# Attention of a three-stage kernel regrouped by pairs of heads, with unnormalised probabilities and outputs scaled at the end

### What is the reference?

```python
def _attn_ref(q, k, v):                      # q, k, v: 4 x 8 heads x 576 x 64
    scores = (1.0 / np.sqrt(D)) * np.matmul(q, k.transpose(0, 1, 3, 2))
    mask = block_i >= block_j                # blocks of 64 positions
    scores = np.where(mask, scores, -1000000000.0)
    scores = scores - np.max(scores, axis=-1, keepdims=True)
    attn = np.exp(scores)
    attn = attn / (np.sum(attn, axis=-1, keepdims=True) + 1e-09)
    return np.matmul(attn, v)

def reference(...):
    x = attn_out.transpose(0, 2, 1, 3).reshape(B * S, H * D)
    x = _moe_ref(x, w_in, w_out, g_ln)       # one dense feed-forward layer
    return _moe2_ref(x, w_gate, w_output_gate, w1, w2)   # eight experts, one per token
```

### What does the change do?

Attention goes by pairs of heads. The scores of a pair are cut into six units: L0 and L1 (queries 384 to 511 of head 0 or 1, 512 keys), M0 and M1 (queries 256 to 383 with 384 keys, and queries 0 to 127 with 128 keys), C (queries 128 to 255 of both heads, 256 keys each) and D (queries 512 to 575 of both heads, one on each half of the partitions, 576 keys). Probabilities are not multiplied by the inverse row sums. Instead the inverses of a pair are spread by a GpSimd copy and five transposes, and VectorE multiplies the pair's output in xT by them, in the course of the next pair. Products with the values skip keys that a query tile doesn't have. GpSimd makes the high part of v too. Weights of the next stage come in chunks of 256 KB into two buffers, where w_out came in one transfer of 2 MB.

```diff
--- before.py
+++ after.py
-KINDS = "ABCD"
-QUERY_TILES = {"A": (0, 1), "B": (2,), "C": (3,), "D": (4,)}
-SPLIT = 2 * P
-EARLY = MASK_BLOCK
+UNITS = ("L0", "M0", "D", "C", "L1", "M1")
+PARTS = {"L0": ((0, 3, 0),), "L1": ((1, 3, 0),), "M0": ((0, 2, 0), (0, 0, 3 * P)), "M1": ((1, 2, 0), (1, 0, 3 * P)),
+         "C": ((0, 1, 0), (1, 1, 2 * P))}
+PT_STEP = SEQ - P
+PT = (KT - 1) * PT_STEP + SEQ
+LOW = 2 * P
...
-        v_raw = sb("v_raw", [P, 2 * KT * HD], F32)
+        v_raw = sb("v_raw", [P, 2, KT * HD], F32)
         q_st = sb("q_st", [P, 2, 2, SEQ], F32R)
         k_hi = sb("k_hi", [P, 2, 2, SEQ], F32R)
         k_lo = sb("k_lo", [P, 2, 2, SEQ], F32R)
-        v_hi = sb("v_hi", [P, 2, 2, KT, HD], F32R)
-        v_lo = sb("v_lo", [P, 2, 2, KT, HD], F32R)
-        prob = {x: sb(f"prob_{x}", [P, 2, w], F32)
-                for x, w in zip(KINDS, (2 * keys_of(0), keys_of(2), keys_of(3), SEQ))}
-        pt_hi = sb("pt_hi", [P, KT, SEQ], F32R)
-        pt_lo = sb("pt_lo", [P, KT, SEQ], F32R)
-        w_raw = sb("w_raw", [P, FC, D], F32)
+        v_hi = sb("v_hi", [P, 2, KT, HD], F32R)
+        v_lo = sb("v_lo", [P, 2, KT, HD], F32R)
+        prob = {u: sb(f"prob_{u}", [P, SEQ if u == "D" else 512], F32) for u in UNITS}
+        pt_hi = sb("pt_hi", [P, 2, PT], F32R)
+        pt_lo = sb("pt_lo", [P, 2, PT], F32R)
+        w_raw = sb("w_raw", [P, 2, D], F32)
...
+        s_bank = {"L0": 0, "M0": 1, "D": 2, "C": 0, "L1": 1, "M1": 2}
+        score = {u: s_ps[:, 512 * s_bank[u]:512 * s_bank[u] + (SEQ if u == "D" else 512)] for u in UNITS}
+        d_tail = s_ps[0:HD, 3 * 512 + HD:3 * 512 + HD + P]
+        inv_tail = s_ps[:, 3 * 512 + 3 * HD:3 * 512 + 3 * HD + P]
+        t_place = {"L0": 0, "M0": 1, "D": 2, "C": 3, "B": 4, "L1": 5, "M1": 6}
...
+            load_heads(k_raw, kT, 0, k_in)
+            load_heads(q_raw, qT, 0, q_in)
+            load_v(0, 0)
+            load_v(1, 0)
+            load_w(0, 0)
+            load_w(1, 1)
+            sp.dma_start(g_col[:, :], g_ln).then_inc(g_in, 16)
+            sp.wait_ge(k_split, 1)
+            load_heads(k_raw, kT, 1, k_in)
+            sp.wait_ge(q_split, 1)
+            load_heads(q_raw, qT, 1, q_in)
...
+            def split_v(h, i):
+                if not is_first(i):
+                    pool.wait_ge(pv_lo[h], i)
+                wait_alone(pool, v_in[h], 16 * (i + 1), walked)
+                raw = v_raw[:, h, :].rearrange("p (j d) -> p j d", j=KT)
+                g.tensor_copy(v_hi[:, h], raw).then_inc(v_high, 1)
+                pool.wait_ge(v_high, 2 * i + h + 1)
+                g.tensor_tensor(v_lo[:, h], raw, v_hi[:, h].bitcast(F32), ALU.subtract).then_inc(v_split[h], 1)
...
+            def widen(p, b):
+                if not is_first(p):
+                    pool.wait_ge(spread, p)
+                wait_alone(pool, inverted, p + 1, walked)
+                g.tensor_copy(inv_wide[:, :, :], row_inv[:, b, 0:8].unsqueeze(2).broadcast_to([P, 8, HD])).then_inc(widened, 1)
...
-            def normalise_c(n, m):
-                act.wait_ge(inverted, 2 * n + 2)
-                nc.scalar.mul(prob["C"][:, m % 2, :], prob["C"][:, m % 2, :], row_inv[:, m % 2, 3:4]).then_inc(normed["C"], 1)
...
+            def exps(u, p, b):
+                if not has(p):
+                    return
+                act.wait_ge(maxed[u], p + 1)
+                parts = [(None, 4, 0)] if u == "D" else PARTS[u]
+                for h, i, c0 in parts:
+                    c = column(h, i)
+                    w = min(P * (i + 1), SEQ)
+                    done = nc.scalar.activation(prob[u][:, c0:c0 + w], score[u][:, c0:c0 + w], ACT.Exp,
+                                                bias=neg_max[:, b, c:c + 1], accum_out=row_sum[:, b, c:c + 1])
+                done.then_inc(exped[u], 1)
...
+            def pair(p, b, c=None):
+                back = not is_first(p)
+                if back:
+                    high("M1", p - 1, 1 - b)
+                exps("M0", p, b)
+                if back:
+                    copy_hi(0, p - 1)
+                high("L0", p, b)
+                exps("D", p, b)
+                if back:
+                    copy_lo(0, p - 1)
+                high("M0", p, b)
+                exps("C", p, b)
+                if c is not None:
+                    scale_weights(p, b, c)
+                high("D", p, b)
+                exps("L1", p, b)
+                if back:
+                    copy_hi(1, p - 1)
+                high("C", p, b)
+                exps("M1", p, b)
+                if back:
+                    copy_lo(1, p - 1)
+                high("L1", p, b)
+                exps("L0", p + 1, 1 - b)
+                if has(p + 2):
+                    high_k(p + 2, b)
...
-            def normalise(m, x):
-                r = rows[x]
-                tiles = QUERY_TILES[x]
-                w = score[x].shape[1] // len(tiles)
-                for a, i in enumerate(tiles):
-                    p = prob[x][0:r, m % 2, a * w:(a + 1) * w]
-                    done = nc.vector.tensor_scalar(p, p, row_inv[0:r, m % 2, i:i + 1], None, ALU.mult)
-                done.then_inc(normed[x], 1)
...
+            def invert(p, b):
+                for u in UNITS:
+                    dve.wait_ge(exped[u], p + 1)
+                v.tensor_scalar(row_inv[:, b], row_sum[:, b], EPS, None, ALU.add).then_inc(eps_added, 1)
+                dve.wait_ge(eps_added, p + 1)
+                v.reciprocal(row_inv[:, b], row_inv[:, b]).then_inc(inverted, 1)
+            def scale_out(p, b):
+                dve.wait_ge(spread, p + 1)
+                dve.wait_ge(lo_copied, 2 * p + 2)
+                dve.wait_ge(hi_copied, 2 * p + 2)
+                x = xT[:, bass.ds(p * SEQ, 4 * P)]
+                v.tensor_tensor(x, t_bank("B", 1 - b), x, ALU.mult)
+                for h in (0, 1):
+                    x = xT[HD * h:HD * h + HD, bass.ds(p * SEQ + 4 * P, HD)]
+                    done = v.tensor_tensor(x, inv_tail[HD * h:HD * h + HD, HD * h:HD * h + HD], x, ALU.mult)
+                done.then_inc(out_scaled, 1)
...
+            def pair(p, b, weights):
+                back = not is_first(p)
+                row_max("D", p, b)
+                if has(p + 1):
+                    scale_q(p + 1)
+                if back:
+                    low("M1", p - 1, 1 - b)
+                row_max("C", p, b)
+                if has(p + 1):
+                    high_q(p + 1, 1 - b)
+                if back:
+                    invert(p - 1, 1 - b)
+                low("L0", p, b)
+                row_max("L1", p, b)
+                low("M0", p, b)
+                high_weights(*weights)
+                row_max("M1", p, b)
+                low("D", p, b)
+                row_max("L0", p + 1, 1 - b)
+                low("C", p, b)
+                if back:
+                    scale_out(p - 1, 1 - b)
+                row_max("M0", p + 1, 1 - b)
+                low("L1", p, b)
...
+            before = {"L0": "C", "M0": "L1", "D": "M1", "C": "L0", "L1": "M0", "M1": "D"}
+            t_before = {"L0": ("L1", 1), "M0": ("M1", 1), "D": ("L0", 0), "C": ("M0", 0), "L1": ("C", 0)}
+            def score_unit(u, p, b):
+                if not has(p):
+                    return
+                if u == "L0":
+                    pe.wait_ge(q_split, p + 1)
+                    pe.wait_ge(k_split, p + 1)
+                if u in ("C", "L1", "M1"):
+                    pe.wait_ge(exped[before[u]], p + 1)
+                elif not is_first(p):
+                    pe.wait_ge(exped[before[u]], p)
+                if u == "D":
+                    if not is_first(p):
+                        pe.wait_ge(lo_ready["D"], p)
+                        if not (type(p) is int and p == 1):
+                            pe.wait_ge(out_scaled, p - 1)
+                    for c0, c1 in ((0, 512), (512, SEQ)):
+                        for h, q0, m in ((1, SEQ - P, P), (0, SEQ - HD, HD)):
+                            lhs = q_st[:, b, h, q0:SEQ]
+                            t.matmul(score["D"][0:m, c0:c1], lhs, k_hi[:, b, h, c0:c1], start=True, stop=False)
+                            done = t.matmul(score["D"][0:m, c0:c1], lhs, k_lo[:, b, h, c0:c1], start=False, stop=True)
+                else:
+                    for h, i, c0 in PARTS[u]:
+                        w = P * (i + 1)
+                        lhs = q_st[:, b, h, P * i:P * (i + 1)]
+                        t.matmul(score[u][:, c0:c0 + w], lhs, k_hi[:, b, h, 0:w], start=True, stop=False)
+                        t.matmul(score[u][:, c0:c0 + w], lhs, k_lo[:, b, h, 0:w], start=False, stop=False)
+                        done = t.matmul(score[u][:, c0 + w - MASK_BLOCK:c0 + w], half_sel[:, :], mask_diag[:, :],
+                                        start=False, stop=True)
+                done.then_inc(scores[u], 1)
...
+            def turn(u, p, b):
+                pe.wait_ge(exped[u], p + 1)
+                if u == "M1":
```

(239 more changed lines are left out.)

343 lines of the change are left out of this document (105 added, 238 removed).

### Where does the old version spend its time?

The page is one execution under the profiler, slowest core; times in us unless marked ns, Lnnn a source line. Parts: engine busy times, 40 slices in busy tenths (PEclk is TensorE's granted clock), DMA queues, the critical chain, the costliest instruction groups (busy, mean ns, idle before and its releaser), DMA issues. The chain is left out here.

```text
span 869.1 us, 15848 instructions
## 1 busy us (share of the span) xinstructions
PE 769.3 (89%) x4233; PEld 609.1 (70%) x4234; DVE 537.9 (62%) x1317; ACT 427.3 (49%) x886; POOL 229.9 (26%) x178
## 2 busy tenths in 40 slices
PE   2699999999999789999999998459999999999981
PEld 1467667666667568888888886348888878888871
DVE  3889999999998266766667666545151156153313
ACT  1698888888887222332332343035252255355325
POOL 2345545554552322223222143000010010010002
PEclk9599999999999899999999999669999999999996
DMA  7333533523520003000000003374371138261600
GB/s 228 89 83 90 144 94 96 136 70 88 121 70 1 11 4 108 27 12 24 12 24 24 13 31 115 122 252 164 107 243 50 37 99 300 89 231 61 225 21 8
DMA packets 30643, 80.97 MB, mean 93 GB/s; under 512 B 4416, under 2 KB 4416, under 8 KB 30464
## 3 DMA queue, kind: packets, MB, share of 16 engines
q1 hardware_dynamic: 26496, 69.58, 26.9%
q0 software_dynamic: 3520, 9.74, 2.9%
q10 hardware_dynamic: 576, 1.06, 0.3%
HBM read 68.51 MB, written 13.69 MB: 95 GB/s over the span
## 5 line engine op out<-in xcount | busy, mean ns | idle before, releaser
L1262 POOL DMA_INDIRECT out<-moe_y,moe_token x25 | 28.9, 1156 | 279.1 <-ACT moe_y L1291 279.1
L1348 DVE TENSOR_TENSOR moe_ht_lo<-moe_ht_ps,moe_ht_hi 128x1024 fp32r<-128x1024 f32 x25 | 30.6, 1223 | 88.8 <-ACT moe_ht_hi L1285 88.8
L362 DVE TENSOR_TENSOR att_pt_lo<-att_t_ps,att_pt_hi 128x512 fp32r<-128x512 f32 (+2 forms) x128 | 73.7, 598 | 8.3 <-ACT att_pt_hi L258 8.0
L1428 PE MATMUL moe_h_ps<-w_hi,moe_x_hi 128*128 x168 | 69.9, 416 | 4.3 <-DVE moe_x_lo L1344 2.2
L258 ACT CAST att_pt_hi<-att_t_ps 128x512 fp32r<-128x512 f32 (+2 forms) x128 | 60.2, 523 | 23.3 <-PE att_t_ps L480 22.8
L1459 PE MATMUL moe_y_ps<-w_hi,moe_ht_hi 128*128 x168 | 68.9, 410 | 2.2 <-DVE moe_ht_lo L1348 2.2
L1428 PE MATMUL moe_h_ps<-w_lo,moe_x_hi 128*128 x168 | 67.9, 404 | 0.0
L1428 PE MATMUL moe_h_ps<-w_hi,moe_x_lo 128*128 x168 | 67.6, 403 | 0.0
L1459 PE MATMUL moe_y_ps<-w_lo,moe_ht_hi 128*128 x168 | 67.0, 399 | 0.0
L1459 PE MATMUL moe_y_ps<-w_hi,moe_ht_lo 128*128 x168 | 66.8, 398 | 0.0
L1359 DVE TENSOR_TENSOR w_lo<-w_raw,w_hi 128x1024 f32 x48 | 55.6, 1220 | 13.9 <-ACT w_hi L1302 13.6
(11 more groups left out here) (251 smaller groups left out, 2149.0 us busy)
## 6 DMA issues: line engine op xcount, KB each, us to landing
w_raw<-in_w SPq DMA_DIRECT2D x64, 512.0 KB, 5.9
att_q_raw<-in_qT SPq DMA_DIRECT2D x32, 288.0 KB, 4.2
att_k_raw<-in_kT SPq DMA_DIRECT2D x32, 288.0 KB, 5.6
moe_x_row<-routed SPq DMA_DIRECT2D x25, 258.0 KB, 3.2
att_v_raw<-in_v SPq DMA_DIRECT2D x16, 320.0 KB, 3.4
att_w_raw<-in_w_out SPq DMA_DIRECT2D x1, 2048.0 KB, 10.2
att_w_raw<-in_w_in SPq DMA_DIRECT2D x8, 256.0 KB, 3.1
routed<-ffn_padding SPq DMA_DIRECT2D x4, 258.0 KB, 3.8
```

Source lines behind the costliest of these rows:

```text
L362: nc.vector.tensor_tensor(pt_cols(pt_lo, x), t_out(x), pt_cols(pt_hi, x).bitcast(F32), ALU.subtract).then_inc(pt_lo_ready[x], 1)
L1262: g.indirect_dma_start(out, bass.IndirectOffsetOnAxis(ap=token[:, k:k + 1], axis=0), y[:, k % 2], None, bounds_check=TOKENS - 1, oob_is_er ...
L1348: v.tensor_tensor(ht_lo[:, :], ht_ps[:, :], ht_hi[:, :].bitcast(F32), ALU.subtract).then_inc(ht_lo_ready, 1)
L1428: done = t.matmul(h_ps[:, n * 512:(n + 1) * 512], xs[:, b, k * P:(k + 1) * P], ws[:, bass.ds(par, 1), k, n * 512:(n + 1) * 512], start=(k ...
```

### How long did it take before?

| | before |
|---|---|
| median of three runs | 868.96 us |
| the profiled execution, its own time | 871.39 us |
| its span | 869.1 us |
| busy of the span: TensorE / weight loads | 769.3 us (89%) / 609.1 us (70%) |
| busy of the span: VectorE, ScalarE, GpSimd | 537.9, 427.3, 229.9 us (62%, 49%, 26%) |
| mean granted TensorE clock | 0.953 |

### Did it help?

Change in run time: -4.1%.

| | before | after |
|---|---|---|
| median of four runs | 868.79 us (868.60 to 870.21) | 832.70 us (829.33 to 835.49) |
| span of the profiled execution | 869.1 us | 831.5 us |
| last write of attention to xT ends at | 294.7 us | 260.0 us |
| from there to the end | 574.4 us | 571.5 us |
| first copy to xT starts at | 44.8 us | 35.3 us |

The ratio is 0.959, with a 95% interval of 0.9564 to 0.9615. Of the 36 us, 34.7 lie inside attention: 20.7 us in fifteen steady pairs and 14.0 us at its two ends.

The account below looks back on a forecast made before the run. The prediction took TensorE to bound attention at 13.3 us a pair: 42 us saved in fifteen steady pairs, perhaps 6 at the start, less about 2 behind the last pair, 46 in all, giving 823 us, range 804 to 842.

Parts of the forecast that it names:

- TensorE becomes the limit: In attention's steady pairs: TensorE's work falls from 14.2 to 13.0 us a pair, as streamed columns fall from 23,424 to 21,376.
- VectorE and ScalarE fall to 10.5 and 9.5 us: In attention, per pair of heads: VectorE's work falls from 14.4 to 10.5 us, ScalarE's from 12.8 to about 9.5.
- Little slack added: In attention's steady pairs: a pair takes 13.3 us, little more than TensorE's 13.0 us of work.
- the steady term: In attention: fifteen steady pairs, at 13.3 us instead of 16.1 each, save 42 us.
- The start gives perhaps 6 us: At attention's start: about 6 us saved, as the 2 MB of w_out no longer compete with the second pair's loads.
- the tail costs 2: Behind attention's last pair: inverting, spreading and scaling cost about 2 us.
- The way to the other side: In attention: fixed orders couple six slots; at 2.8 us each a pair takes 16.8, the kernel 878 us; slower: chance 0.07.

### Why was the prediction right about the direction, and what in it missed?

The kernel became 36 us faster (0.959, interval 0.9564 to 0.9615), where 46 were forecast. The measured outcome has this main cause: before, VectorE (96% busy) and TensorE (93%) held the steady state together, and the change takes work off both, 3.4 us of VectorE's and 1.8 of TensorE's in a pair of heads, so that a pair takes 14.81 us instead of 16.19; and without the normalisation and its waits the stage gets going sooner. TensorE isn't filled better by it: it stands still 1.6 us a pair, for 1.2 before. Relieving VectorE alone doesn't do it: with only the normalisation left out, the old kernel's pair fell to 15.77 us, with TensorE 96% busy. Nor did regrouping alone, in the one placement of the old normalisation that was run, ahead of the new units' transposes: that kernel took 925.4 us. Of the 34.7 us that attention gained, leaving the normalisation out of the old kernel accounts for 14.5 (8.9 ahead of the first output copy), skipping unneeded keys for 3.5 more, and the new output scaling costs 3.3. The remaining 20 us (34.7 less 14.5 and 3.5, plus 3.3) come with the pairwise units, their order and the new start together; these weren't taken apart further. The terms depend on the order, too: in the new one the normalisation, as placed, costs 91 us of attention and not 14.5.

The forecast came within 10 us by luck in part: fifteen pairs gave 20.7 us where 42 were forecast, and the two ends gave 14.0 where the start and the tail were to give 4.

**TensorE becomes the limit, with 13.0 us of work a pair: the work came out right, by two errors.** It measured 13.2 us. Its work before was put too low, though (14.2 us for 15.0), and its fall too small (1.2 for 1.8). It is the busiest engine after (89%), but its work alone doesn't set the pair, as is shown below.

**VectorE and ScalarE fall to 10.5 and 9.5 us: too low.** They measured 12.1 and 11.3. Their work before was read from windows that hold the slow start and the tail, and so came out at 14.4 and 12.8 us a pair, where the steady state alone gives 15.5 and 13.9. What was taken off was nearly right for VectorE (3.9 forecast, 3.4 measured), less so for ScalarE (3.3 and 2.6). One row grew: the scaling of q took 1.50 us instead of 0.76, because the new order starts it inside a GpSimd subtraction. The trace shows VectorE's end 0.6 us behind GpSimd's and, right after, GpSimd's 0.45 us cast stretched to 0.98 in its turn. The Trainium skill, "SBUF — State Buffer", section "SBUF: two separate sides", says that the two engines take a shared port pair as "an exclusive lock, not a bandwidth split"; the trace agrees, as the scaling's 0.6 us behind GpSimd's end are near the 0.76 that it takes alone.

**"Little slack added", 13.3 us a pair: this step failed.** The pair took 14.81 us, 1.6 above TensorE's work, and the steady term gave 20.7 us for the 42 forecast. What stood in its place is a wait of 1.45 us in each pair: TensorE stood before head 1's products with the values for the low part of M1 (one unit of head 1's transposed probabilities), which VectorE's fixed order placed behind a maximum that it had to wait for and behind the slowed scaling of q. That the wait was real was shown by moving the low part ahead of the scaling, but still behind the maximum: attention became 6.9 us shorter, and the kernel took 826.4 us. That it wasn't the whole was shown by the same run: the pair came to 14.3 us, and two shorter waits for VectorE's low parts took its place. The intervals of the two whole times (0.9478 to 0.9572, and 0.9564 to 0.9615) just overlap; it is the trace that tells them apart. No kernel was run with the low part ahead of the maximum as well; what would bring a pair to TensorE's 13.2 us stays open.

**The start gives perhaps 6 us, since the 2 MB of w_out no longer compete with the second pair's loads, and the tail costs 2: too small, and its reason was wrong.** The two ends together gave 14.0 us, 9.5 of them ahead of the first copy to xT. In the kernel before, the transfer was issued at 4.4 us and landed 10.2 us later, at 14.6; the second pair's loads were issued only at 14.7:

```profile
4.43 0.43 SPq L146 DMA_DIRECT2D att_w_raw<-in_w_out  x1
14.73 1.11 SPq L138 DMA_DIRECT2D att_q_raw<-in_qT  x2
```

So they never competed. What released the second loads, at 14.7 us, was the end of VectorE's first subtraction for k: it took 2.58 us beside GpSimd's subtraction for v, and 1.36 in the kernel after, where GpSimd stood idle then and the loads went out at 12.95 us. Slow besides was VectorE's work behind these loads (kernel before, VectorE, then GpSimd):

```profile
24.99 1.56 DVE L346 TENSOR_SCALAR att_row_inv<-att_row_sum 128x3 f32<-128x3 f32 x1 [1.19 <-ACT att_prob_B L245]
...
26.80 2.90 DVE L357 TENSOR_SCALAR att_prob_A<-att_prob_A,att_row_inv 128x256 f32<-128x256 f32 x2
```

```profile
23.88 2.64 POOL L194 TENSOR_TENSOR att_q_st<-att_q_raw,att_q_st 64x1152 fp32r<-64x1152 f32 x1 [10.40 <-DVE att_q_st L325]
26.66 2.61 POOL L198 TENSOR_TENSOR att_k_lo<-att_k_raw,att_k_hi 128x1152 fp32r<-128x1152 f32 x1
```

The first inversion and the first multiplications took 4.5 us, where the same instructions take 0.8 later on, because each fell behind one of GpSimd's subtractions; with the normalisation left out, the first output copy came 8.9 us earlier. TensorE's clock is in this too: its granted share was 0.50 from 24 to 42 us in the kernel before, from about 24 to 30 in the kernel after, and never below 1.00 up to 50 us with the normalisation left out. How the start divides between the waits and the clock stays open. Only moving the second pair's split behind the first exponentials and maxima, with the normalisation kept, brought 4.7 us there and 3.3 at the end of attention.

**The way to the other side**, six coupled slots of 2.8 us, would have made the kernel slower. It didn't come about: a slot took 2.47 us. With the old normalisation in this order it took 3.4.

### What carries over to other kernels?

Before crediting the relief of one engine, read the next one's share in a window of the steady state alone: here TensorE stood at 93% beside VectorE's 96%, so that taking 26 points off VectorE shortened the pair by only 2.6%. When several engines end near 90%, forecast the pair from the fixed orders, step by step, and not from the largest sum of work; look above all for an engine that waits for fresh data while a result that another engine needs already lies ready behind it. And leaving out a step between exponential and transpose can be worth more than its duration, where the order gives it a short lead: here the pair was 5.6 us shorter without it, in the one placement that was run and with the lower clock of that run included.

### What did the runs show of the hardware?

A VectorE scaling of 128x1152 float32 values in SBUF took 0.75 us alone and 1.50 us when it was issued 0.9 us before the end of a GpSimd subtraction; one of 3 values took 1.56 us instead of 0.16. A subtraction with both operands in SBUF, 128x1152, took 2.58 us beside a GpSimd subtraction and 1.36 without. The 128x512 subtractions from PSUM with an SBUF operand kept their 0.63 to 0.69 us throughout. These delays moved with the order: shifting one instruction took 0.65 us off the scaling and added 0.6 us to the cast behind it and 0.4 to the weights' copy. Of TensorE's clock, the granted share was 1.00 in the steady state of the kernels before and after, and 0.85, a mean over its two levels (1.2 and 2.4 GHz), where TensorE waited for every unit. In the kernel before it stood at the lower level from 24 to 42 us, after TensorE had worked 1.4 of the six us up to 24, and through much of this stretch TensorE waited again (busy 1.05 of 4 us from 26, 1.22 of 4 from 34).
